# Three visits of TensorE for two pairs of heads, in a linear-attention and two-layer MLP chain

## The chip, the cores and the metric

One core of one Trainium2 chip runs the whole program in one launch. The metric is device time in microseconds, from the start of the program to its end, as the median of several executions. A profiled execution gives a span (first to last instruction) a little shorter than its own device time.

## The reference

```python
# q, k, v, alpha: (B=4, H=8, S=768, D=48), float32
for t in range(S):
    state = alpha[:, :, t, :, None] * state + einsum('bhd,bhe->bhde', k[:, :, t], v[:, :, t])
    y[:, :, t] = einsum('bhd,bhde->bhe', q[:, :, t], state)
x = y as (3072 tokens, 384)
x = relu(x @ w_in) ** 2 @ w_out           # w_in (384, 2048), w_out (2048, 384)
h = x @ w2_in
out = (h * sigmoid(h)) @ w2_out           # same sizes
```

## The kernel before, in words

The sequence is cut in six units of 128 tokens (times four batches: 512 columns). The eight heads make four pairs, so the attention has 24 pairs of work, numbered 0 to 23; pair n belongs to unit n // 4 and its output is needed when the first MLP of that unit begins.

The first MLP runs in 96 steps F, 16 for a unit. A step on TensorE is the first product of step F (nine matmuls of 512 columns into the bank `h_ps[F % 2]`, line L1147) and the second product of step F - 2 (nine matmuls into `z_ps`, L1161). Each product is three matmuls for one float32 product, since operands are split in a high and a low part. ScalarE then makes relu, its rounded square and its square (L1454, L1457, L1460), VectorE the low part (`low_g`, L1841). The attention of the pairs of later units is laid beside these steps by a table written out by hand: `stage_step(kind, n)` names the step in which pair n has each of its stages, and `beside(F)` lists what step F carries.

The stages of a pair n >= 4 (128 tokens cut in two halves of 64):

- **A** (VectorE only): alpha is transposed (`a_turn`, L1685), scanned backward and forward into products of decays (`a_scan` L1713, `a_grow` L1728), sixteen scans in all. ScalarE follows with `bound_decay` (L1364), which reads the result of the scans.
- **KQ** (VectorE only): k and q are transposed (L1685) and scaled (`k_stage` L1746, `q_stage` L1760).
- **S** (TensorE `s_halves`, L1018 and L1029): scores and the transposed k, 64 small matmuls in `job_ps[1]` and `job_ps[2]`. VectorE masks the scores (`s_stage`, L1772), ScalarE copies the transposed k (`kt_copy`, L1384).
- **I** (TensorE `i_halves`, L1051): k times v, 32 small matmuls (16 from pair 20 on). VectorE updates the state (`decay_stage` L1797, `i_stage` L1804, L1806, L1809).
- **Y** (TensorE `y_halves`, L1124 and L1132): the output, 64 small matmuls. ScalarE and VectorE add its two parts (`y_copy` L1398, `y_stage` L1817), SyncE moves it to `x_raw`.

On TensorE a step runs: first product, the stages Y and S, second product, and then stage I, which stands behind it (`behind`). Y of a pair is laid beside S of the next pair, except for the last pair of a unit, whose Y has a step of its own. So two pairs take four visits of the small matmuls, and a Y of its own one more. Where Y borrows a bank of `h_ps`, the next first product waits for `y_copied`.

Each engine carries out its program in the order in which it is written. On VectorE a step F is written in this order: S and Y of step F, KQ of step F, `low_g` of step F, then the A and I of step F. From pair 9 on, pair n has A in step 4n - 21 (pair 9 one later), KQ in 4n - 19, S and I in 4n - 18, Y in the step of the next S. ScalarE has relu, squares, copies of step F and then `bound_decay` for the A of step F - 1.

After step 95 the second MLP follows, with fewer products by a Strassen-like scheme (`product`, L1190; `second_piece`, L1226; `last_product`, L1246). The change doesn't touch it.

Of the kernel before, what the change touches and what calls it, by code (L numbers as in the profile page):

```python
# [153 lines left out]

def beside_scores(n):

    return n >= PAIRS and n % PAIRS < PAIRS - 1


def stage_step(kind, n):  # L160

    if kind == "Y" and beside_scores(n):
        return stage_step("S", n + 1)
    if n < 2 * PAIRS:
        return {"A": 1, "KQ": 2 if n == PAIRS else 3, "S": 4, "I": 4, "Y": 5}[kind] + 3 * (n - PAIRS)
    if n == 2 * PAIRS:
        return {"A": 13, "KQ": 14, "S": 16, "I": 16, "Y": 17}[kind]
    return {"A": -20 if n == 2 * PAIRS + 1 else -21, "KQ": -19, "S": -18, "I": -18, "Y": -16}[kind] + 4 * n
# [8 lines left out]
def behind(kind, n):  # L177

    return kind == "I"

# [34 lines left out]
def beside(step):  # L215

    jobs = BESIDE.get(step, []) if isinstance(step, int) and step >= 0 else []
    return sorted(jobs, key=lambda j: ("Y", "S", "I", "A", "KQ").index(j[0]))

# [44 lines left out]
def build(nc, q, k, v, alpha, w1_in, w1_out, w2_in, w2_out, out):  # L264
    z_dram = nc.dram_tensor("z_scratch", (UNITS, DM, UT), F32, kind="Internal").ap()
    ctx = ExitStack()
    with ctx:
# [18 lines left out]
        with ExitStack() as one:  # L286
# [5 lines left out]
            kp_t = sb("kp_t", [P, BATCH, P], F32, one)  # L292
            y_sb = [sb(f"y_sb{i}", [ROWS, UT], F32, one) for i in range(2)]
            state = sb("state", [ROWS, PAIRS, BATCH, 64], F32, one)
# [122 lines left out]
        grouped = {n: [x[:].rearrange("p b (c d) -> p b c d", c=GROUP)[:, :, :, 0:32] for x in nat_sb[n]] for n in "akq"}  # L417
        kp = [x[0:ROWS] for x in kp_sb]
        rest = [x[:, 0:SCANS // 2].rearrange("r (b t) -> r b t", b=BATCH)[:, :, 0:P + 1] for x in decay]
        grown = [x[:, SCANS // 2:].rearrange("r (b t) -> r b t", b=BATCH)[:, :, 0:P + 1] for x in decay]  # L420
# [43 lines left out]
        def later_y(n):  # L464

            return (h_ps[(stage_step("Y", n) - 1) % 2][:] if beside_scores(n) else job_ps[2], job_ps[0])
        half_i = (job_ps[2], job_ps[1])

        half_score = [x[:].rearrange("s b t -> s (b t)")[:, 0:BATCH * HALF] for x in score]
        half_state = [x[0:ROWS].rearrange("s b t -> s (b t)")[:, BATCH * HALF:BATCH * (HALF + HD)] for x in score]  # L470
# [137 lines left out]
        def _(sp):  # L608
# [36 lines left out]

            def repack_halves(p):
                for row, kk, to, n in repack_pieces(p):
                    h, r = divmod(row, 64)
                    for i, cols in enumerate((slice(0, UT // 2), slice(UT // 2, UT))):
                        sp.dma_start(x_raw[to:to + n, kk, cols], y_sb[p % 2][64 * i + r:64 * i + r + n, h * UT // 2:(h + 1) * UT // 2]  # L650
                                     ).then_inc(y_moved[p % 2], 16)

            def stage(kind, n):
                more = n + 2 <= LASTP
                if kind == "A" and more:
                    load_nat("a", n + 2)
                if kind in ("K", "KQ") and more:
                    load_nat("k", n + 2)
                if kind in ("Q", "KQ") and more:
                    load_nat("q", n + 2)  # L660
                if kind == "Y":
                    if n % PAIRS == 0:

                        wait(sp, x_lo_made, KD * (n // PAIRS))
                    wait(sp, y_copied, y_count(n + 1))
                    repack_halves(n % PAIRS)
                    if more:
                        load_v(n + 2)
# [284 lines left out]
        def _(pe):  # L953
# [37 lines left out]
            def s_stage(n):  # L991
# [4 lines left out]
                wait(pe, s_copied, 2 * min(n, PAIRS - 1))  # L996
                if n > PAIRS and not beside_scores(n - 1):
                    wait(pe, y_copied, y_count(n))
                if n > PAIRS and has_state(n - 1):
                    wait(pe, state_made, n - PAIRS)  # L1000
# [40 lines left out]
            def i_halves(n):  # L1041

                wait(pe, kt_copied, n + 1)
                v_loaded(n)

                wait(pe, masked, 2 * (n + 1))
                for b in range(BATCH):
                    for h, cols in ((0, slice(0, 64)), (1, head_rows(1))):
                        for half in (0, 1) if has_state(n) else (0,):
                            tokens = slice(half * HALF, (half + 1) * HALF)  # L1050
                            last = nc.tensor.matmul(half_i[half][cols, b * HD:(b + 1) * HD], kp_t[tokens, b, cols],  # L1051
                                                    v_tile(n)[tokens, b, h, :], start=True, stop=True, skip_group_check=True)
                last.then_inc(i_made, 1)
# [49 lines left out]
            def y_halves(n):  # L1103
# [7 lines left out]
                if n > PAIRS:  # L1111
                    wait(pe, y_copied, y_count(n))
                if beside_scores(n):
                    wait(pe, act_made, stage_step("Y", n))
                v_flat = v_tile(n).rearrange("t b h d -> t (b h d)")

# [10 lines left out]
                for h in (0, 1):  # L1127
                    for b in (0, 2, 1, 3):
                        for half in (0, 1):
                            tokens, at = slice(half * HALF, (half + 1) * HALF), (2 * b + h) * HD  # L1130
                            out_cols, cols = to(half, b, BATCH + 2 * h + b % 2)
                            last = nc.tensor.matmul(out_cols, v_flat[tokens, at:at + cols],  # L1132
                                                    half_score[h][tokens, b * HALF:(b + 1) * HALF],
                                                    start=True, stop=True, skip_group_check=True)
# [127 lines left out]
            for F in range(STEPS):  # L1262
# [3 lines left out]
                for kind, n in beside(F - 1):  # L1266
                    if kind == "Y" and beside_scores(n):
                        pe.wait_ge(y_copied, y_count(n + 1))
                first_product(u, u % 2, f, win_hi, win_lo, TILES[-1:] if F < 2 else TILES)
                if F == 0:  # L1270
# [85 lines left out]
        def _(act):  # L1356
# [31 lines left out]
            def y_copy(n):  # L1388
                y_slot_free(n // PAIRS, n % PAIRS)
                wait(act, y_made, n + 1)  # L1390
                if n < PAIRS:
                    nc.scalar.activation(y_sb[n % 2][:], first_y[0:ROWS, :], ACT.Copy).then_inc(y_copied, 1)
                    return

                if beside_scores(n):
                    to = y_sb[n % 2][:].rearrange("p (c k t) -> p k c t", c=BATCH, k=2)
                    for k in (0, 1):
# [3 lines left out]
                    return  # L1401
                nc.scalar.activation(y_sb[n % 2][:].rearrange("p (c k t) -> p k c t", c=BATCH, k=2),
                                     y_ps[0:ROWS, :].rearrange("p (k x) -> p k x", k=2)[:, :, UT // 2:].rearrange(
# [277 lines left out]
        def _(dve):  # L1681
# [6 lines left out]
            def a_turn(n):  # L1688

                wait(dve, y_made, n - 1)  # L1690
                turn("a", n, kp_sb[n % 2][:])
# [71 lines left out]
            def s_stage(n):  # L1763
                wait(dve, y_made, n)
                wait(dve, s_made, n + 1)
# [4 lines left out]
                for h in (0, 1):  # L1770
                    if n >= PAIRS:
                        nc.vector.tensor_tensor(half_score[h].rearrange("s (b t) -> s b t", b=BATCH),  # L1772
                                                job_ps[1 + h][:, 0:BATCH * HALF].rearrange("s (b t) -> s b t", b=BATCH),
# [6 lines left out]
            def i_parts(n):  # L1780
                p = n % PAIRS
                first, second = (x.rearrange("d (b e) -> d b e", b=BATCH) for x in half_state)
                factors = [half_rest[n % 2][:, half::2, 0:1].to_broadcast([ROWS, BATCH, HD]) for half in (0, 1)]
                sums = [x[0:ROWS, 0:BATCH * HD].rearrange("d (b e) -> d b e", b=BATCH) for x in half_i]
                return n - PAIRS, state[:, p, :, 0:HD], first, second, factors, sums
# [25 lines left out]
            def y_stage(n):  # L1811

                wait(dve, within_copied, n - PAIRS + 1)
                if beside_scores(n):
                    for k in (0, 1):
                        to = y_sb[n % 2][:, k * UT // 2:(k + 1) * UT // 2]
                        last = nc.vector.tensor_tensor(to, later_y(n)[k][0:ROWS, 0:UT // 2], to, ALU.add)  # L1817
                    last.then_inc(y_copied, 1)
                    return
                sums = y_sb[n % 2][:].rearrange("p (h x) -> p h x", h=2)  # L1820
                nc.vector.tensor_tensor(sums, y_ps[0:ROWS, :].rearrange("p (h x) -> p h x", h=2)[:, :, 0:UT // 2], sums,
# [95 lines left out]
            for F in range(STEPS):  # L1917
                u, f = divmod(F, NF)
                jobs_here = beside(F)
                for kind, n in jobs_here:  # L1920
                    if kind == "S":
                        s_stage(n)
                for kind, n in jobs_here:
                    if kind == "Y" and beside_scores(n):
                        y_stage(n)
# [16 lines left out]
                for kind, n in jobs_here:  # L1942
                    if kind == "I":
                        decay_stage(n)
# [3 lines left out]
                for kind, n in jobs_here:  # L1948
                    if kind == "I":
                        i_stage(n)  # L1950
# [4 lines left out]
                for kind, n in jobs_here:  # L1955
                    if kind == "Y" and n != 2 * PAIRS - 1 and not beside_scores(n):
                        y_stage(n)
# [144 lines left out]
```

## Time and profile before

| what | value |
|---|---|
| median of three executions | 874.49 us (872.96 to 875.09) |
| the profiled execution, its own time | 872.96 us |
| its span | 871.1 us |
| TensorE busy | 857.6 us, 98% |
| VectorE busy | 544.1 us, 62% |
| ScalarE busy | 436.1 us, 50% |
| granted TensorE clock | 1.00 |

The span lies 1.9 us within the time of its own execution. TensorE is idle for 13.5 us of it (871.1 less 857.6), 3.9 us of these before its first instruction. Steps 16 to 79, in which pairs 8 to 23 are worked, lie between about 107 and 422 us.

### The profile page before, as it was taken

The numbers are of one execution on the slowest core, as the hardware profiler recorded it, in microseconds if no ns is written. First come the engines' busy times: TensorE is split into PE (matmuls) and PEld (weight loads), VectorE is DVE, ScalarE is ACT, GpSimd is POOL, SyncE is SP. The second block draws the span as 40 slices with busy tenths as digits, with TensorE's granted clock in tenths as the row PEclk, the third lists the DMA queues.
The fourth block names the chain that finished last, engine by engine and source line by source line (L and its number), as shares of the span: only waits on it lengthen the run. The fifth ranks groups of instructions, "written<-read, shape, count | busy, mean of one in ns | idle before, by whom it ended". The sixth has DMA issues, their size and how long they took to land.

```text
span 871.1 us, 17668 instructions
## 1 busy us (share of the span) xinstructions
PE 857.6 (98%) x6834; PEld 708.1 (81%) x6834; DVE 544.1 (62%) x1087; ACT 436.1 (50%) x785; POOL 106.4 (12%) x127
## 2 busy tenths in 40 slices
PE   7999999999999999999999999999999999999998
PEld 6778778888888888888888888888888888888898
DVE  7789877777667667773435556556754446766620
ACT  5765644555445445544567644446434335554410
POOL 3463300000000000000454003003030003000000
PEclk9999999999999999999999999999999999999999
DMA  8884453334333333300412352000230000110010
GB/s 172 233 236 108 101 133 71 82 70 107 76 84 106 75 75 70 104 20 25 158 38 67 60 111 72 0 1 1 53 94 0 1 1 2 36 37 1 1 49 29
DMA packets 134204, 60.04 MB, mean 69 GB/s; under 512 B 81824, under 2 KB 129312, under 8 KB 134112
## 3 DMA queue, kind: packets, MB, share of 16 engines
q1 hardware_dynamic: 130800, 58.14, 27.1%
q8 instruction: 56, 0.92, 0.5%
q10 hardware_dynamic: 3312, 0.69, 0.4%
q14 instruction: 36, 0.29, 0.1%
HBM read 45.02 MB, written 9.44 MB: 63 GB/s over the span
## 4 chain that ended last, share of the span: by engine, by line
PE 95%; DVE 2%; issue 1%; ACT 1%; SPq 1%; DMA 1%; DVEq 0%; ACTq 0%
PE h_ps L1147 22%; PE z_ps L1161 22%; PE h_ps L1190 21%; PE z_ps L1226 11%; PE jobs L1226 7%; PE jobs L1246 3%; PE jobs L1051 1%; PE jobs L1018 1%; PE jobs L1029 1%; PE h_ps L1246 1%; PE h_ps L1124 1%; PE h_ps L1132 1%; DVE decay L1728 1%; PE jobs L1124 0%; PE z_ps L1089 0%
## 5 line engine op out<-in xcount | busy, mean ns | idle before, releaser
L1454 ACT ACTIVATE g<-h_ps 128x512 f32<-128x512 f32 x96 | 57.1, 595 | 160.1 <-PE h_ps L1147 158.0
L1548 ACT ACTIVATE sum<-sum 128x512 f32<-128x512 f32 x96 | 60.5, 630 | 137.8 <-DVE sum L1902 111.4
L1841 DVE TENSOR_TENSOR g_lo<-g,g_hi 128x512 fp32r<-128x512 f32 x96 | 68.7, 717 | 85.9 <-ACT g L1460 85.9
L1902 DVE TENSOR_TENSOR sum<-h_ps,sum 128x512 f32<-128x512 f32 x120 | 82.9, 691 | 57.7 <-PE h_ps L1190 55.1
L1147 PE MATMUL h_ps<-x_hi,win_hi 128*128 128x512 f32 x288 | 114.9, 399 | 2.1 <-DVE x_lo L1833 1.3
L1161 PE MATMUL z_ps<-g_hi,wout_hi 128*128 128x512 f32 x282 | 112.8, 400 | 0.0
L1147 PE MATMUL h_ps<-x_lo,win_hi 128*128 128x512 f32 x288 | 112.3, 390 | 0.0
L1147 PE MATMUL h_ps<-x_hi,win_lo 128*128 128x512 f32 x288 | 112.2, 390 | 0.0
L1161 PE MATMUL z_ps<-g_hi,wout_lo 128*128 128x512 f32 x282 | 110.1, 390 | 0.0
L1161 PE MATMUL z_ps<-g_lo,wout_hi 128*128 128x512 f32 x282 | 110.0, 390 | 0.0
L1190 PE MATMUL h_ps<-s_hi,t_hi 128*128 128x512 f32 x264 | 103.0, 390 | 0.2 <-DVE sum L1902 0.2
L1190 PE MATMUL h_ps<-s_lo,t_hi 128*128 128x512 f32 x264 | 102.7, 389 | 0.0
L1190 PE MATMUL h_ps<-s_hi,t_lo 128*128 128x512 f32 x264 | 102.7, 389 | 0.0
L1897 DVE TENSOR_TENSOR ring_lo<-sum,ring_hi 128x512 fp32r<-128x512 f32 x80 | 57.5, 719 | 63.3 <-ACT ring_hi L1561 63.3
L1147 PEld LDWEIGHTS h_ps<-x_hi,win_hi 128*128 128x128 f32 x288 | 54.0, 188 | 15.0 <-DVE x_lo L1833 1.5
L1147 PEld LDWEIGHTS h_ps<-x_hi,win_lo 128*128 128x128 f32 x288 | 54.1, 188 | 11.5
L1147 PEld LDWEIGHTS h_ps<-x_lo,win_hi 128*128 128x128 f32 x288 | 54.1, 188 | 10.3
L1161 PEld LDWEIGHTS z_ps<-g_hi,wout_hi 128*128 128x128 f32 x282 | 52.9, 188 | 11.7
L1161 PEld LDWEIGHTS z_ps<-g_hi,wout_lo 128*128 128x128 f32 x282 | 52.9, 188 | 11.4
L1457 ACT ACTIVATE g_hi<-g 128x512 fp32r<-128x512 f32 x96 | 60.7, 632 | 3.1
L1161 PEld LDWEIGHTS z_ps<-g_lo,wout_hi 128*128 128x128 f32 x282 | 53.0, 188 | 10.3
L1460 ACT ACTIVATE g<-g 128x512 f32<-128x512 f32 x96 | 59.1, 616 | 0.0
(177 smaller groups left out, 1577.1 us busy)
## 6 DMA issues: line engine op xcount, KB each, us to landing
z_scratch<-z_sb SPq DMA_DIRECT2D x18, 256.0 KB, 2.8
pre<-z_scratch SPq DMA_DIRECT2D x18, 256.0 KB, 3.9
v_sb<-in_v SPq DMA_DIRECT2D x44, 96.0 KB, 2.6
out_x<-z_stage SPq DMA_DIRECT2D x80, 48.0 KB, 1.7
nat_a<-in_alpha SPq DMA_DIRECT2D x40, 88.0 KB, 2.2
nat_k<-in_k SPq DMA_DIRECT2D x40, 88.0 KB, 2.3
nat_q<-in_q SPq DMA_DIRECT2D x40, 88.0 KB, 2.2
nat_a<-in_alpha SPq DMA_DIRECT2D x40, 80.0 KB, 2.3
```

The source lines that it names most:

```text
L1147: last = nc.tensor.matmul(h_ps[f % 2][:], w[:, f, tile(kk)], x[par][:, kk, :], start=(kk == TILES[0] and n == 0), stop=(kk == TILES[-1] an ...
L1161: last = nc.tensor.matmul(z_ps[m][:], w[:, f, tile(m)], x, start=(f == 0 and n == 0), stop=(f == NF - 1 and n == 2), skip_group_check=True)
L1190: last = nc.tensor.matmul(bank[:], w[j][:, tile(t)], y[:, x, :], start=(c == 0 and k == 0), stop=(c == len(FACTORS[r]) - 1 and k == 2))
L1226: last = nc.tensor.matmul(pair_bank(t, m), w[f][:, tile(m)], x, start=(first and c == 0), stop=(final and c == 2), skip_group_check=True)
L1246: last = nc.tensor.matmul(token_ps[b][:, 0:DM], x[:, tile(b)], w[f][:], start=(f == 0 and n == 0), stop=(f == NF - 1 and n == 2))
L1454: nc.scalar.activation(g[f % 2][:], h_ps[f % 2][:], ACT.Relu).then_inc(act_made, 1)
L1457: nc.scalar.activation(high, g[f % 2][:], ACT.Copy if second else ACT.Square).then_inc(g_hi_made, 1)
L1460: nc.scalar.activation(g[f % 2][:], g[f % 2][:], ACT.Square).then_inc(g_made, 1)
L1548: nc.scalar.activation(at[:], at[:], ACT.Silu).then_inc(silu_made, 1)
L1841: nc.vector.tensor_tensor(low, g[f % 2][:], high.bitcast(F32), ALU.subtract).then_inc(g_lo_made, 1)
L1897: nc.vector.tensor_tensor(low, s_b[TILE_IN[i]][:], high.bitcast(F32), ALU.subtract).then_inc(tile_lo_made, 1)
L1902: nc.vector.tensor_tensor(to[:], h_ps[(PRODUCTS * n + r) % 2][:], other[:], ALU.add).then_inc(summed, 1)
```

## The change

The diff below does the following from pair 8 on ("coupled" pairs).

- Pairs 8 and 9, 10 and 11, and so on are couples. The first of a couple has its S beside Y of the pair before; its I is laid beside S of the second (in front of it, and no longer behind the second product); its Y is laid beside I of the second. So a couple has three visits.
- The steps are new. For units 3 to 5 a couple begins at step `base`: A of the first at base - 4, A of the second at base - 2, KQ of the first at base - 1, S of the first and Y of the pair before at base, KQ of the second at base + 1, I of the first and S of the second at base + 3, Y of the first and I of the second at base + 5 (base + 4 where base is a unit's step 12). base is 36, 44, 52, 60 and 68. Pairs 8 to 13 have a table of their own, with their S in steps 16, 19, 22, 25, 28 and 31.
- I of a first pair goes to the bank of `h_ps` that Y borrows elsewhere, and to `job_ps[0]`; the next first product waits for `first_added`, and VectorE does its state update ahead of `s_stage`. Y of every coupled pair but the last borrows a bank of `h_ps`.
- All coupled outputs go to one buffer, `y_sb[0]`, and the masked scores of second pairs to the memory of the other (`y_tiles[1]`). So `y_copy` waits for the output of the pair before to be moved.
- A few waits of A and S on VectorE are for earlier events than before (`kt_made` and `y_made` of earlier pairs), since the Y of a pair comes later than its successor's S.

```diff
+COUPLED = 8
+def coupled(n):
+    return n >= COUPLED
+def beside_others(n):
+    return n != LASTP if coupled(n) else n >= PAIRS and n % PAIRS < PAIRS - 1 and n + 1 != COUPLED
+def sums_first(n):
+    return coupled(n) and n % 2 == 0
+def couple_step(kind, n):
+    first = n - n % 2
+    if first < 14:
+        at = {8: {"A": 13, "KQ": 14, "S": 16, "I": 19, "Y": 20}, 9: {"A": 16, "KQ": 17, "S": 19, "I": 20, "Y": 22},
+              10: {"A": 19, "KQ": 21, "S": 22, "I": 25, "Y": 26}, 11: {"A": 22, "KQ": 24, "S": 25, "I": 26, "Y": 28},
+              12: {"A": 25, "KQ": 27, "S": 28, "I": 31, "Y": 32}, 13: {"A": 28, "KQ": 29, "S": 31, "I": 32, "Y": 36}}
+        return at[n][kind]
+    base = 4 * first - 20
+    outputs = 4 if base % NF == 12 else 5
+    if n % 2 == 0:
+        return base + {"A": -4, "KQ": -1, "S": 0, "I": 3, "Y": outputs}[kind]
+    return base + {"A": -2, "KQ": 1, "S": 3, "I": outputs, "Y": 7 if n == LASTP else 8}[kind]
...
 def behind(kind, n):
-    return kind == "I"
+    return kind == "I" and not coupled(n)
...
-    return sorted(jobs, key=lambda j: ("Y", "S", "I", "A", "KQ").index(j[0]))
+    return sorted(jobs, key=lambda j: ("Y", "I", "S", "A", "KQ").index(j[0]))
+def y_slot(n):
+    return 0 if coupled(n) else n % 2
...
+        def half_i(n):
+            if sums_first(n):
+                return h_ps[(stage_step("I", n) - 1) % 2][:], job_ps[0]
+            return job_ps[2], job_ps[1]
+        def half_score(n):
+            if coupled(n) and n % 2:
+                return [y_tiles[1][:, h * BATCH * HALF:(h + 1) * BATCH * HALF] for h in (0, 1)]
...
+                if sums_first(n):
+                    pe.wait_ge(act_made, stage_step("I", n))
+                    pe.wait_ge(y_copied, y_count(n))
...
+                if sums_first(n) and has_state(n):
+                    pe.wait_ge(state_made, n - PAIRS + 1)
...
-                    if kind == "Y" and beside_scores(n):
+                    if kind == "Y" and beside_others(n):
                         pe.wait_ge(y_copied, y_count(n + 1))
+                    if kind == "I" and sums_first(n):
+                        pe.wait_ge(first_added, n - PAIRS + 1)
...
             def y_copy(n):
                 y_slot_free(n // PAIRS, n % PAIRS)
+                if n > COUPLED:
+                    wait(act, y_moved[(n + 1) % 2], moved((n + 1) // PAIRS, (n + 1) % PAIRS))
...
             def a_turn(n):
-                wait(dve, y_made, n - 1)
+                if coupled(n):
+                    wait(dve, kt_made, n - 1)
+                else:
+                    wait(dve, y_made, n - 1)
...
             def s_stage(n):
-                wait(dve, y_made, n)
+                wait(dve, y_made, n - 1 if n > COUPLED else n)
+                if n == COUPLED + 1:
+                    wait(dve, y_moved[n % 2], moved(n // PAIRS, n % PAIRS))
...
                 jobs_here = beside(F)
+                for kind, n in jobs_here:
+                    if kind == "I" and sums_first(n):
+                        decay_stage(n)
+                        i_stage(n)
                 for kind, n in jobs_here:
                     if kind == "S":
                         s_stage(n)
```

## Rows read from the trace of the kernel before

**Rows 1.** The page: span, busy time by engine, chain that ended last.

```profile
span 871.1 us, 17668 instructions
...
PE 857.6 (98%) x6834; PEld 708.1 (81%) x6834; DVE 544.1 (62%) x1087; ACT 436.1 (50%) x785; POOL 106.4 (12%) x127
...
PE 95%; DVE 2%; issue 1%; ACT 1%; SPq 1%; DMA 1%; DVEq 0%; ACTq 0%
```

**Rows 2.** The timeline of TensorE, 390 to 410 us: start us, duration us, instruction.

```profile
390.40 0.39 PE L1147 MATMUL h_ps<-x_hi,win_lo 128*128 128x512 f32 x1
...
394.48 0.39 PE L1147 MATMUL h_ps<-x_hi,win_lo 128*128 128x512 f32 x1
...
395.74 0.67 PE L1018 MATMUL jobs<-qp,kp 48*64 48x64 f32 x32
...
397.13 0.39 PE L1161 MATMUL z_ps<-g_lo,wout_hi 128*128 128x512 f32 x1
...
398.74 0.39 PE L1161 MATMUL z_ps<-g_hi,wout_lo 128*128 128x512 f32 x1
...
400.00 0.40 PE L1147 MATMUL h_ps<-x_lo,win_hi 128*128 128x512 f32 x1
...
405.70 0.39 PE L1147 MATMUL h_ps<-x_hi,win_lo 128*128 128x512 f32 x1
...
407.44 0.39 PE L1161 MATMUL z_ps<-g_lo,wout_hi 128*128 128x512 f32 x1
```

**Rows 3.** The timeline of TensorE at step 18, with the idle time.

```profile
120.10 0.39 PE L1147 MATMUL h_ps<-x_hi,win_lo 128*128 128x512 f32 x1
...
122.89 0.69 PE L1018 MATMUL jobs<-qp,kp 48*64 48x64 f32 x32 [1.33 <-issue]
```

**Rows 4.** The timeline of VectorE, steps 16 to 18.

```profile
112.17 0.68 DVE L1841 TENSOR_TENSOR g_lo<-g,g_hi 128x512 fp32r<-128x512 f32 x1
...
115.01 0.36 DVE L1809 TENSOR_TENSOR state<-jobs,score 112x192 f32<-112x192 f32 x1
...
117.11 2.05 DVE L1728 TENSOR_TENSOR_SCAN decay<-kp,decay,floor 112x64 f32<-112x64 f32 x8
...
122.10 0.69 DVE L1760 TENSOR_TENSOR qp<-w_ring,decay 112x512 f32<-112x512 f32 x1
```

**Rows 5.** The timeline of VectorE around pair 15, steps 39 to 42.

```profile
228.48 0.69 DVE L1841 TENSOR_TENSOR g_lo<-g,g_hi 128x512 fp32r<-128x512 f32 x1 [2.90 <-ACT g L1460]
...
232.16 2.05 DVE L1728 TENSOR_TENSOR_SCAN decay<-kp,decay,floor 112x64 f32<-112x64 f32 x8
234.13 0.66 DVE L1841 TENSOR_TENSOR g_lo<-g,g_hi 128x512 fp32r<-128x512 f32 x1
234.71 1.08 DVE L1685 STREAM_TRANSPOSE kp<-nat_k 128x512 f32<-128x512 f32 x1
...
237.57 0.69 DVE L1760 TENSOR_TENSOR qp<-w_ring,decay 112x512 f32<-112x512 f32 x1
...
241.79 0.41 DVE L1817 TENSOR_TENSOR y_sb<-h_ps,y_sb 112x256 f32<-112x256 f32 x1
242.12 0.41 DVE L1817 TENSOR_TENSOR y_sb<-jobs,y_sb 112x256 f32<-112x256 f32 x1
```

**Rows 6.** The timeline of TensorE, last first-product matmul of step 42.

```profile
238.48 0.39 PE L1147 MATMUL h_ps<-x_hi,win_lo 128*128 128x512 f32 x1
```

**Rows 7.** The timeline of ScalarE in the same stretch.

```profile
234.24 1.07 ACT L1364 ACTIVATE w_ring<-decay 112x1040 bf16<-112x1040 f32 x1 [1.72 <-DVE decay L1728]
...
235.31 0.58 ACT L1454 ACTIVATE g<-h_ps 128x512 f32<-128x512 f32 x1
...
238.90 0.60 ACT L1454 ACTIVATE g<-h_ps 128x512 f32<-128x512 f32 x1 [1.82 <-PE h_ps L1147]
...
240.85 0.38 ACT L1398 ACTIVATE y_sb<-jobs 112x256 f32<-112x256 f32 x1
```

**Rows 8.** DMA issues: KB each, median us to landing.

```profile
x_raw<-y_sb SPq DMA_DIRECT2D x60, 48.0 KB, 2.0
```

More of the change, by code:

```diff
@@ L152, in outs @@
     return 256 * units if units < UNITS else 256 * (units - 1) + LAST_OUT
-def beside_scores(n):
-    return n >= PAIRS and n % PAIRS < PAIRS - 1
+COUPLED = 8
[17 more added lines that the diff above has]
+    return base + {"A": -2, "KQ": 1, "S": 3, "I": outputs, "Y": 7 if n == LASTP else 8}[kind]
 def stage_step(kind, n):
-    if kind == "Y" and beside_scores(n):
+    if coupled(n):
+        return couple_step(kind, n)
+    if kind == "Y" and beside_others(n):
         return stage_step("S", n + 1)
@@ L292, in build @@
             kp_t = sb("kp_t", [P, BATCH, P], F32, one)
-            y_sb = [sb(f"y_sb{i}", [ROWS, UT], F32, one) for i in range(2)]
+            y_tiles = [sb(f"y_sb{i}", [P, UT], F32, one) for i in range(2)]
             state = sb("state", [ROWS, PAIRS, BATCH, 64], F32, one)
@@ L418, in build @@
         kp = [x[0:ROWS] for x in kp_sb]
+        y_sb = [x[0:ROWS] for x in y_tiles]
         rest = [x[:, 0:SCANS // 2].rearrange("r (b t) -> r b t", b=BATCH)[:, :, 0:P + 1] for x in decay]
@@ L464, in later_y @@
         def later_y(n):
-            return (h_ps[(stage_step("Y", n) - 1) % 2][:] if beside_scores(n) else job_ps[2], job_ps[0])
-        half_i = (job_ps[2], job_ps[1])
-        half_score = [x[:].rearrange("s b t -> s (b t)")[:, 0:BATCH * HALF] for x in score]
+            return (h_ps[(stage_step("Y", n) - 1) % 2][:] if beside_others(n) else job_ps[2], job_ps[0])
+        def half_i(n):
[5 more added lines that the diff above has]
+                return [y_tiles[1][:, h * BATCH * HALF:(h + 1) * BATCH * HALF] for h in (0, 1)]
+            return [x[:].rearrange("s b t -> s (b t)")[:, 0:BATCH * HALF] for x in score]
         half_state = [x[0:ROWS].rearrange("s b t -> s (b t)")[:, BATCH * HALF:BATCH * (HALF + HD)] for x in score]
@@ L644, in repack, with repack_halves @@
                     sp.dma_start(x_raw[to:to + n, kk, :], y_sb[p % 2][row:row + n, :]).then_inc(y_moved[p % 2], 16)
-            def repack_halves(p):
+            def repack_halves(pair):
+                p, y = pair % PAIRS, y_sb[y_slot(pair)]
                 for row, kk, to, n in repack_pieces(p):
@@ L649, in repack_halves @@
                     for i, cols in enumerate((slice(0, UT // 2), slice(UT // 2, UT))):
-                        sp.dma_start(x_raw[to:to + n, kk, cols], y_sb[p % 2][64 * i + r:64 * i + r + n, h * UT // 2:(h + 1) * UT // 2]
+                        sp.dma_start(x_raw[to:to + n, kk, cols], y[64 * i + r:64 * i + r + n, h * UT // 2:(h + 1) * UT // 2]
                                      ).then_inc(y_moved[p % 2], 16)
@@ L665, in stage @@
                     wait(sp, y_copied, y_count(n + 1))
-                    repack_halves(n % PAIRS)
+                    repack_halves(n)
                     if more:
@@ L996, in s_stage @@
                 wait(pe, s_copied, 2 * min(n, PAIRS - 1))
-                if n > PAIRS and not beside_scores(n - 1):
+                if n > PAIRS and not beside_others(n - 1):
                     wait(pe, y_copied, y_count(n))
-                if n > PAIRS and has_state(n - 1):
+                if n > PAIRS and has_state(n - 1) and not sums_first(n - 1):
                     wait(pe, state_made, n - PAIRS)
@@ L1050, in i_halves @@
                             tokens = slice(half * HALF, (half + 1) * HALF)
-                            last = nc.tensor.matmul(half_i[half][cols, b * HD:(b + 1) * HD], kp_t[tokens, b, cols],
+                            last = nc.tensor.matmul(half_i(n)[half][cols, b * HD:(b + 1) * HD], kp_t[tokens, b, cols],
                                                     v_tile(n)[tokens, b, h, :], start=True, stop=True, skip_group_check=True)
@@ L1112, in y_halves @@
                     wait(pe, y_copied, y_count(n))
-                if beside_scores(n):
+                if beside_others(n):
                     wait(pe, act_made, stage_step("Y", n))
+                if sums_first(n) and has_state(n):
+                    pe.wait_ge(state_made, n - PAIRS + 1)
                 v_flat = v_tile(n).rearrange("t b h d -> t (b h d)")
@@ L1132, in y_halves @@
                             last = nc.tensor.matmul(out_cols, v_flat[tokens, at:at + cols],
-                                                    half_score[h][tokens, b * HALF:(b + 1) * HALF],
+                                                    half_score(n)[h][tokens, b * HALF:(b + 1) * HALF],
                                                     start=True, stop=True, skip_group_check=True)
@@ L1266, in _ @@
                 for kind, n in beside(F - 1):
-                    if kind == "Y" and beside_scores(n):
+                    if kind == "Y" and beside_others(n):
                         pe.wait_ge(y_copied, y_count(n + 1))
+                    if kind == "I" and sums_first(n):
+                        pe.wait_ge(first_added, n - PAIRS + 1)
                 first_product(u, u % 2, f, win_hi, win_lo, TILES[-1:] if F < 2 else TILES)
@@ L1393, in y_copy @@
                     return
-                if beside_scores(n):
-                    to = y_sb[n % 2][:].rearrange("p (c k t) -> p k c t", c=BATCH, k=2)
+                if beside_others(n):
+                    to = y_sb[y_slot(n)][:].rearrange("p (c k t) -> p k c t", c=BATCH, k=2)
                     for k in (0, 1):
@@ L1401, in y_copy @@
                     return
-                nc.scalar.activation(y_sb[n % 2][:].rearrange("p (c k t) -> p k c t", c=BATCH, k=2),
+                nc.scalar.activation(y_sb[y_slot(n)][:].rearrange("p (c k t) -> p k c t", c=BATCH, k=2),
                                      y_ps[0:ROWS, :].rearrange("p (k x) -> p k x", k=2)[:, :, UT // 2:].rearrange(
@@ L1688, in a_turn @@
             def a_turn(n):
-                wait(dve, y_made, n - 1)
+                if coupled(n):
+                    wait(dve, kt_made, n - 1)
+                else:
+                    wait(dve, y_made, n - 1)
                 turn("a", n, kp_sb[n % 2][:])
@@ L1771, in s_stage @@
                     if n >= PAIRS:
-                        nc.vector.tensor_tensor(half_score[h].rearrange("s (b t) -> s b t", b=BATCH),
+                        nc.vector.tensor_tensor(half_score(n)[h].rearrange("s (b t) -> s b t", b=BATCH),
                                                 job_ps[1 + h][:, 0:BATCH * HALF].rearrange("s (b t) -> s b t", b=BATCH),
@@ L1783, in i_parts @@
                 factors = [half_rest[n % 2][:, half::2, 0:1].to_broadcast([ROWS, BATCH, HD]) for half in (0, 1)]
-                sums = [x[0:ROWS, 0:BATCH * HD].rearrange("d (b e) -> d b e", b=BATCH) for x in half_i]
+                sums = [x[0:ROWS, 0:BATCH * HD].rearrange("d (b e) -> d b e", b=BATCH) for x in half_i(n)]
                 return n - PAIRS, state[:, p, :, 0:HD], first, second, factors, sums
@@ L1813, in y_stage @@
                 wait(dve, within_copied, n - PAIRS + 1)
-                if beside_scores(n):
+                if beside_others(n):
                     for k in (0, 1):
-                        to = y_sb[n % 2][:, k * UT // 2:(k + 1) * UT // 2]
+                        to = y_sb[y_slot(n)][:, k * UT // 2:(k + 1) * UT // 2]
                         last = nc.vector.tensor_tensor(to, later_y(n)[k][0:ROWS, 0:UT // 2], to, ALU.add)
@@ L1819, in y_stage @@
                     return
-                sums = y_sb[n % 2][:].rearrange("p (h x) -> p h x", h=2)
+                sums = y_sb[y_slot(n)][:].rearrange("p (h x) -> p h x", h=2)
                 nc.vector.tensor_tensor(sums, y_ps[0:ROWS, :].rearrange("p (h x) -> p h x", h=2)[:, :, 0:UT // 2], sums,
@@ L1923, in _ @@
                 for kind, n in jobs_here:
-                    if kind == "Y" and beside_scores(n):
+                    if kind == "Y" and beside_others(n):
                         y_stage(n)
@@ L1942, in _ @@
                 for kind, n in jobs_here:
-                    if kind == "I":
+                    if kind == "I" and not sums_first(n):
                         decay_stage(n)
@@ L1948, in _ @@
                 for kind, n in jobs_here:
-                    if kind == "I":
+                    if kind == "I" and not sums_first(n):
                         i_stage(n)
@@ L1955, in _ @@
                 for kind, n in jobs_here:
-                    if kind == "Y" and n != 2 * PAIRS - 1 and not beside_scores(n):
+                    if kind == "Y" and n != 2 * PAIRS - 1 and not beside_others(n):
                         y_stage(n)
```

## The prediction

> **What bounds the kernel now.** I read the page first. TensorE is busy for 857.6 of 871.1 us and holds 95% of the chain that ended last [rows 1]. So what counts is what TensorE runs, and each moment for which it waits. Then its timeline. Call T(F) the start of the last matmul of the first product of step F. A step without attention takes 394.48 - 390.40 = 4.08 us for 18 matmuls, 0.227 us each [rows 2]. A visit's cost is the time from the last large matmul before it to the second large one after it, less two intervals of 0.227. Y and S together (128 small matmuls) take 397.13 - 394.48 - 0.45 = 2.20 us; Y alone (64) 407.44 - 405.70 - 0.45 = 1.29 us; I alone 400.00 - 398.74 - 0.45 = 0.81 us [rows 2]. From the first two, 64 small matmuls cost 0.91 us and a visit has a fixed part of 1.29 - 0.91 = 0.38 us. (I, with 32, should be 0.38 + 0.46 = 0.84, which is near 0.81.) The third view is VectorE's timeline, since S on TensorE needs the scaled q of its pair. Before the change TensorE waits for it once among the pairs from 8 on: at step 18, S of pair 9 starts at 122.89, right after VectorE ended q at 122.10 + 0.69 = 122.79 [rows 3, 4].
>
> **Part 1, fewer visits.** Before, pairs 8 to 23 have 16 visits with S (12 of them with Y), 16 with I, 4 with Y alone: 36. After, eight couples have three each and the last Y one: 25. The small matmuls are the same in number. 11 x 0.38 = 4.2 us less. Bounds: 0 if the joint visits drain between their kinds as they do toward the large ones (nothing in the Y and S visit says so), 4.2 if not. I take 4.2.
>
> **Part 2, the wait at step 18.** S of a pair starts 395.74 - 394.48 = 1.26 us after T when Y stands ahead of it [rows 2]. At step 18 it started at 122.89 in place of 120.10 + 1.26 = 121.36 [rows 3]: 1.53 us lost. The cause is that A of pair 9 is in step 16, KQ in 17, S in 18. After, that S is in step 19 and VectorE has a step more. 1.5 us less.
>
> **Part 3, S of the first of a couple.** Here the change moves work into the pattern that cost time at step 18. From base 36 on, A of the second pair is at base - 2 and KQ of the first at base - 1; VectorE runs in order, so KQ of the first stands behind the sixteen scans of the second, and S of the first is due at base. The chain before, for pair 15, is A at S - 3: T(39) is 238.48 less three steps, 226.24. `low_g` starts at 228.48, when ScalarE has the square, the scans end at 232.16 + 2.05 = 234.21 (T(39) + 7.97), `low_g` of the next step takes 234.71 - 234.13 = 0.58, q ends at 237.57 + 0.69 = 238.26, that is 0.22 before T(42) [rows 5, 6]. With A one step later, all this moves by 4.08, less the one `low_g` that then comes behind KQ: q ends at T - 0.22 + 4.08 - 0.58 = T + 3.28. S wants to start at T + 1.26 and starts 0.10 after q [rows 3, 4]. The wait is 3.38 - 1.26 = 2.12 us, at each of steps 36, 44, 52, 60 and 68. TensorE's program is in order too, so the second product stands behind S and nothing hides this.
>
> **Part 4, ScalarE late by its own read of the scans.** In steps 32, 48 and 64 the A of the next couple's first pair shares the step with Y and I. VectorE then ends the y sums at about T + 3.5 (below), and from `low_g` through decay, turn, I and scans it takes 117.11 + 2.05 - 112.17 = 6.99 us [rows 4]: T + 10.5. Two steps on, T has grown by 4.08 + 1.74 + 4.08 = 9.90 (1.74 is a visit of 96 small matmuls, 0.38 + 96 x 0.0142), so the scans end at T + 0.6 of steps 34, 50 and 66. `bound_decay` waits for them and stands ahead of relu; the next relu starts 235.31 - 234.24 = 1.07 us after it began [rows 7], at T + 1.7 in place of T + 0.42 (238.90 against 238.48) [rows 6, 7]. That makes `low_g` and A of the second pair 1.3 us later, in just the step base - 2. So the wait is 2.12 + 1.3 = 3.4 us at steps 36 and 52, and 3.0 at 68, where I of pair 21 has no state update (0.36 us less [rows 4]). Together 3.4 + 3.4 + 3.0 + 2 x 2.12 = 14.0 us.
>
> **Part 5, Y of the first of a couple.** The next first product waits for `y_copied`. ScalarE ends its copies at 240.85 + 0.38 = 241.23, T + 2.75 [rows 6, 7]; VectorE's two sums take 242.12 + 0.41 - 241.79 = 0.74 [rows 5]. So they end at about T + 3.5. The next first product is due at T + 0.23 + 2.04 + 1.74 = T + 4.0, so the new visit of Y and I stalls nothing where VectorE is free. At steps 41 and 57 it isn't: A of the next pair sits one step earlier, and its scans end at T + 7.97 - 4.08 = T + 3.9, the sums at T + 4.6 or 4.7. 0.7 us lost at each, 1.4 in all (0 if the scans came half a microsecond sooner). The last couple (Y at 73) has no A before it.
>
> **What costs nothing.** I of the first ahead of S of the second: its first sum is made some 1.3 us after T (visit entry 0.31, 32 matmuls 0.46, one sum of 0.36 as in rows 4), and the first product wants it at T + 4.0; the cover is S and the second product, and without them it would cost about 1 us a couple. The move of Y ahead of the next y copy: the closest are steps 20 and 22, 26 and 28, where the sums end at T(20) + 3.5 and ScalarE comes to the next copy at T(22) + 2.1, T(20) + 12; 8 us for the waits and issues of SyncE and moves that land in 2.0 us [rows 8]. The loads for pairs n + 2 are issued at the same stages as before and have six steps or more. In unit 2 with its three steps a pair no KQ stands right behind another pair's A and before its own S: KQ at 17, 21, 24, 27 and 29 leaves S at 19, 22, 25, 28 and 31 a q that is ready. The moved waits are for events that lie steps back.
>
> **The sum.** -4.2 - 1.5 + 14.0 + 1.4 = +9.7 us. Against the profiled execution's own time: 872.96 + 9.7 = 882.7. That execution was the fastest of three; the median lies 1.5 above, and gives 884.2.
>
> **Rivals.**
> 1. *ScalarE's part does not come* (VectorE reaches the scans sooner than I sum up): 14.0 becomes 5 x 2.12 = 10.6, the time 880.8. For it: 1.3 us hang on several small terms. Against it: relu has already been delayed in this way in the kernel before, when the scans ended at 234.21 [rows 5, 7]. 0.15.
> 2. *Faster: the waits at S stay away*, and the saved visits stand: 874.5 - 5.7 = 868.8. It decides once the five waits and the two of part 5 fall under 5.7 us together, some 1 us a couple, so q would have to end over 1 us sooner than I have it. For it: TensorE is 98% busy, so all that it drops is gained. Against it: step 18 shows the same three steps with its wait [rows 3, 4]. 0.10, of which 0.02 for a balance within 0.3%. By the Trainium skill's page "TensorE: Matmul & The Clock Gate", section "Architectural detail", the queues of ScalarE and VectorE are strictly first in, first out; by that rule this rival has no way to come, and the trace agrees, with q of pair 9 ended 0.10 us before its S.
> 3. *Joint visits save nothing*: 888.4, Y, I and S each paying 0.38. 0.06.
> 4. *The clock falls after the longer waits.* The granted clock is full over the whole span before, but the longest wait between two matmuls in the list of waits is 1.33 us, that of step 18 [rows 3]. If three waits of some 3 us each brought the lower level for a step, a step of 4.08 us at half speed would cost 4.1 more: up to 12 us, 896. The same page's section "Why this matters for your kernels" warns of idle gaps between bursts of matmuls, after which the clock goes to its lower level; no run here has shown it. 0.06.
>
> **How the numbers follow.** My forecast has 0.63. The time is that of the forecast, 884. Lower end 878: rival 1 with part 5 at zero is 879.4, and a little for shorter waits. Upper end 890: rival 3 with the spread of the three executions. Outside lie rival 2 and most of rival 4, under 2 in 10. A measurement here can tell about 0.3% (2.6 us) from no change. Slower by more: 0.63 + 0.15 + 0.06 + 0.06 = 0.90, of which I give 0.02 to a shortfall of all terms at once; faster 0.08, within 0.04.
>
> **What the changed kernel's profile would show.** 25 visits instead of 36, with the small matmuls of a Y and I visit at 1.7 us. No idle before S of pair 9. Before L1018's successor in the source, idle at steps 36, 44, 52, 60 and 68 of 2.1 or 3.4 us, each ended by VectorE's scaled q, with VectorE busy without a gap through scans, k and q. Relu late by 1.3 us in steps 34, 50 and 66. The first product waiting at steps 42 and 58 for y sums. I am wrong if TensorE is not idle at those five steps, or if another wait exceeds them.

## The result and the profile after

The changed kernel takes 889.48 us (median of six, 887.13 to 895.95); the kernel before, measured beside it, 873.72. The ratio is 1.0189 (95% interval 1.0161 to 1.0216): slower, by more than was forecast. The forecast was 884 with an upper end of 890; the ratio applied to the 874.49 us on which it was made gives 891.0, beyond that end.

The page of the changed kernel, with the granted clock in 40 slices of the span:

```profile
span 887.0 us, 17687 instructions
...
PE 862.5 (97%) x6834; PEld 714.2 (81%) x6834; DVE 544.8 (61%) x1090; ACT 436.5 (49%) x788; POOL 106.1 (12%) x127
...
PEclk9999999999999899989999999999999999999999
...
PE 83%; DVE 8%; issue 4%; ACT 3%; SPq 1%; DMA 1%; DVEq 0%; ACTq 0%
```

The span has grown by 15.9 us. TensorE's busy time has grown too, from 857.6 to 862.5 us with the same 6834 matmuls [rows 1], though there are fewer visits; and its share of the chain fell from 95 to 83%, with VectorE at 8% in place of 2%. The granted clock has two slices below full.

The list of TensorE's waits (us in total, times, longest):

```profile
PE jobs L1062 <- issue: 12.0, 5, 2.8
...
PE h_ps L1196 <- DVE y_sb L1875: 0.8, 2, 0.4
```

Five waits before S where there was one, and two for y sums.

The timeline of TensorE at step 52:

```profile
291.98 0.39 PE L1196 MATMUL h_ps<-x_hi,win_lo 128*128 128x512 f32 x1
...
296.28 1.13 PE L1062 MATMUL jobs<-qp,kp 48*64 48x64 f32 x32 [2.84 <-issue]
...
298.17 0.79 PE L1210 MATMUL z_ps<-g_hi,wout_hi 128*128 128x512 f32 x1
298.76 0.63 PE L1210 MATMUL z_ps<-g_lo,wout_hi 128*128 128x512 f32 x1
299.19 0.63 PE L1210 MATMUL z_ps<-g_hi,wout_lo 128*128 128x512 f32 x1
```

The last large matmul of the first product starts at 291.98, S at 296.28, in place of 293.24: 3.04 us lost. The idle time of 2.84 us is 0.2 less than that, so the five waits with 12.0 us of idle time cost 13.0 us. Behind the wait the small matmuls and the large ones are slow: 0.43 us from 298.76 to 299.19, where rows 2 have 0.23.

At step 44 the wait is shorter, and the clock falls later:

```profile
249.79 0.39 PE L1196 MATMUL h_ps<-x_hi,win_lo 128*128 128x512 f32 x1
...
253.20 0.69 PE L1062 MATMUL jobs<-qp,kp 48*64 48x64 f32 x32 [1.94 <-issue]
...
254.84 0.62 PE L1210 MATMUL z_ps<-g_hi,wout_lo 128*128 128x512 f32 x1
255.25 0.63 PE L1210 MATMUL z_ps<-g_hi,wout_hi 128*128 128x512 f32 x1
...
258.24 0.40 PE L1196 MATMUL h_ps<-x_lo,win_hi 128*128 128x512 f32 x1
258.48 0.40 PE L1196 MATMUL h_ps<-x_hi,win_lo 128*128 128x512 f32 x1
```

S comes at 253.20, 2.15 us late. The large matmuls are at full pace at first, then start 0.41 us apart from 254.84 on, and 0.24 again from 258.24.

The same with the granted clock, in stretches of the changed kernel (us; busy us of TensorE, its weight loads, VectorE, ScalarE and GpSimd with counts; granted clock; DMA share; GB/s):

```profile
291.00:296.00 5.00, 2.44 (x71) 1.79 (x69) 4.93 (x11) 3.24 (x7) 0.00 (x0) 0.98 0.27 64
296.00:302.00 6.00, 5.72 (x73) 4.88 (x74) 4.28 (x9) 0.59 (x2) 0.00 (x0) 0.50 0.38 95
337.00:341.00 4.00, 2.06 (x103) 1.60 (x105) 3.87 (x5) 3.22 (x7) 0.00 (x0) 1.00 0.39 92
341.00:345.00 4.00, 4.00 (x58) 3.37 (x48) 3.15 (x7) 0.49 (x1) 0.00 (x0) 1.00 0.39 96
```

After the wait of step 52 the granted clock is 0.50, its level of 1.2 GHz, for the whole stretch from 296 to 302 us, while TensorE is busy for 5.72 of 6 us. After the wait of step 60 (337 to 341) it stays at 1.00, the level of 2.4 GHz.

What the lower clock cost can be read from the start of S to the first matmul of the next step's second product:

```profile
260.10 0.39 PE L1210 MATMUL z_ps<-g_hi,wout_hi 128*128 128x512 f32 x1
...
304.48 0.39 PE L1210 MATMUL z_ps<-g_hi,wout_hi 128*128 128x512 f32 x1
...
340.44 0.69 PE L1062 MATMUL jobs<-qp,kp 48*64 48x64 f32 x32 [1.94 <-issue]
...
345.73 0.39 PE L1210 MATMUL z_ps<-g_hi,wout_hi 128*128 128x512 f32 x1
```

At step 60, with a full clock, this takes 345.73 - 340.44 = 5.29 us; at step 44 it takes 260.10 - 253.20 = 6.90, which is 1.6 more; at step 52 it takes 304.48 - 296.28 = 8.20, and at step 68 8.21, which is 2.9 more each. Together that is 7.4 us in this execution. Step 36, with the same idle time as step 52 (2.84 us), took 5.29 and lost nothing by its clock.

VectorE and ScalarE from step 48 to 52:

```profile
277.35 0.69 DVE L1899 TENSOR_TENSOR g_lo<-g,g_hi 128x512 fp32r<-128x512 f32 x1
...
282.01 2.05 DVE L1784 TENSOR_TENSOR_SCAN decay<-kp,decay,floor 112x64 f32<-112x64 f32 x8
...
286.96 0.69 DVE L1899 TENSOR_TENSOR g_lo<-g,g_hi 128x512 fp32r<-128x512 f32 x1 [2.32 <-ACT g L1513]
...
290.65 2.05 DVE L1784 TENSOR_TENSOR_SCAN decay<-kp,decay,floor 112x64 f32<-112x64 f32 x8
292.62 1.10 DVE L1738 STREAM_TRANSPOSE kp<-nat_k 128x512 f32<-128x512 f32 x1
...
295.49 0.69 DVE L1816 TENSOR_TENSOR qp<-w_ring,decay 112x512 f32<-112x512 f32 x1
```

```profile
284.10 1.07 ACT L1415 ACTIVATE w_ring<-decay 112x1040 bf16<-112x1040 f32 x1 [0.69 <-DVE decay L1784]
...
285.17 0.58 ACT L1507 ACTIVATE g<-h_ps 128x512 f32<-128x512 f32 x1
```

Pair 18's scans end at 284.06, `bound_decay` runs at 284.10 and relu of step 50 at 285.17. Only then comes `low_g` of step 50 (286.96), A of pair 19 with scans to 292.70, and without a gap KQ of pair 18, until 296.18. S starts at 296.28, 0.10 later: the same distance as in rows 3 and 4.

The visit of Y and I at step 48, and the wait for y sums at the end of step 41, both in the changed kernel:

```profile
273.89 0.39 PE L1196 MATMUL h_ps<-x_hi,win_lo 128*128 128x512 f32 x1
...
276.08 0.39 PE L1210 MATMUL z_ps<-g_lo,wout_hi 128*128 128x512 f32 x1
```

```profile
238.90 0.39 PE L1210 MATMUL z_ps<-g_hi,wout_lo 128*128 128x512 f32 x1
239.69 0.50 PE L1196 MATMUL h_ps<-x_hi,win_hi 128*128 128x512 f32 x1 [0.40 <-DVE y_sb L1875]
```

The visit of Y and I at step 48 costs 276.08 - 273.89 - 0.45 = 1.74 us, as summed. The next first product at step 42 starts 0.79 us after the last matmul in place of 0.23, and 0.11 more is lost in its first matmuls: 0.7 us in all.

### The profile page after: what moved, and what is told of

The parts are those of the page before. It is cut to its first block, busy times and chain, and to the rows that moved or that the text cites. A ratio compares the mean times of both kernels' runs of the same rounds, so it can differ in the third digit from the quotient of the medians.

```text
span 887.0 us, 17687 instructions
## 1 busy us (share of the span) xinstructions
PE 862.5 (97%) x6834; PEld 714.2 (81%) x6834; DVE 544.8 (61%) x1090; ACT 436.5 (49%) x788; POOL 106.1 (12%) x127
## 4 chain that ended last, share of the span: by engine, by line
PE 83%; DVE 8%; issue 4%; ACT 3%; SPq 1%; DMA 1%; DVEq 0%; ACTq 0%
PE h_ps L1239 20%; PE z_ps L1210 17%; PE h_ps L1196 17%; PE z_ps L1275 11%; PE jobs L1275 7%; PE jobs L1295 3%; DVE decay L1784 3%; DVE decay L1769 2%; DVE kp L1738 2%; PE jobs L1062 1%; PE jobs L1073 1%; PE h_ps L1295 1%; ACT g L1507 1%; ACT g L1513 1%; DVE kp L1802 1%
## 5 line engine op out<-in xcount | busy, mean ns | idle before, releaser
L1210 PE MATMUL z_ps<-g_hi,wout_hi 128*128 128x512 f32 x282 | 115.4, 409 | 0.0
L1210 PE MATMUL z_ps<-g_hi,wout_lo 128*128 128x512 f32 x282 | 112.2, 398 | 0.0
L1210 PE MATMUL z_ps<-g_lo,wout_hi 128*128 128x512 f32 x282 | 111.9, 397 | 0.0
```

Of the source, the lines that this page charges most:

```text
L1210: last = nc.tensor.matmul(z_ps[m][:], w[:, f, tile(m)], x, start=(f == 0 and n == 0), stop=(f == NF - 1 and n == 2), skip_group_check=True)
```

## The experiments

Theory 1 was that VectorE's order makes the waits at S (A of the second pair ahead of KQ of the first, both behind what ScalarE released late), and that the granted clock falls because TensorE idles there. Theory 2 was that joint visits, or the waits that the couples add, lower the clock or cost time themselves.

**A of the second pair later (second_later).**

```diff
-    return base + {"A": -2, "KQ": 1, "S": 3, "I": outputs, "Y": 7 if n == LASTP else 8}[kind]
+    return base + {"A": 0, "KQ": 2, "S": 3, "I": outputs, "Y": 7 if n == LASTP else 8}[kind]
```

> The couples with A of the second pair at base (not base - 2) and its KQ at base + 2 (not base + 1), so that KQ of the first stands behind no scans. Theory 1 (the waits at S of the first come from the order on VectorE, and the clock falls because of them): the five waits (13.0 us in the profile of the changed kernel) and the stretches at the lower clock (about 7.4 us of delay) go, the two waits for y sums (1.4 us) stay: some 869 us, granted clock 1.00. Theory 2 (the clock falls because of the joint visits themselves): the waits go, the lower clock stays, about 876 us.

Measured: 868.97 us, ratio to the kernel before 0.9943 (0.9921 to 0.9964), granted clock 1.00. The waits at S are not in its list; what waits beside the steps is

```profile
PE h_ps L1196 <- DVE y_sb L1875: 0.8, 2, 0.4
```

Two numbers in one table make the changed kernel 20 us faster and turn a loss into a gain. All of the loss hung on where A of the second pair stands, with its KQ one step behind its old place, and theory 2's clock at joint visits is out: the visits are all there, at full clock.

**A of the first pair earlier (first_earlier).**

```diff
-        return base + {"A": -4, "KQ": -1, "S": 0, "I": 3, "Y": outputs}[kind]
+        return base + {"A": -5, "KQ": -1, "S": 0, "I": 3, "Y": outputs}[kind]
```

> The couples with A of the first pair at base - 5 (beside S of the couple before) in place of base - 4, the rest as in the changed kernel. Theory 1: relu is no longer late in steps base - 2, so the waits at steps 36, 52 and 68 fall from about 3.0 to 2.1 us, like those at 44 and 60; the waits for y sums (1.4 us) go; 886 us if the clock falls as often, 878 us if it doesn't fall after the shorter waits. A rival for the longer waits (DMA or the z copies at the unit's step 1) would leave them at 3.0.

Measured: 883.90 us, ratio 1.0116 (1.0090 to 1.0142). The waits, and the clock in four stretches (two with the wait of steps 36 and 44, and what follows each):

```profile
PE jobs L1062 <- issue: 9.7, 5, 1.9
```

```profile
208.00:213.00 5.00, 3.06 (x133) 2.47 (x131) 4.21 (x6) 3.34 (x7) 0.00 (x0) 0.97 0.22 51
213.00:217.00 4.00, 4.00 (x14) 3.21 (x12) 3.69 (x8) 0.49 (x1) 0.00 (x0) 0.62 0.59 132
250.50:255.00 4.50, 2.57 (x131) 2.07 (x129) 3.85 (x5) 3.20 (x7) 0.00 (x0) 1.00 0.44 100
255.00:259.00 4.00, 4.00 (x23) 3.29 (x18) 3.67 (x8) 0.49 (x1) 0.00 (x0) 1.00 0.38 89
```

All five waits are alike now, 1.9 us idle each. Relu of step 50 starts at 283.38, 0.42 us after the last matmul of its first product at 282.96, so it is late no more. So the longer waits at 36, 52 and 68 did come from ScalarE, which read the first pair's scans ahead of relu. The time lies between the two that were expected: the clock fell after two of the five waits (0.62 from 213 to 217 us), and stayed full after the others.

**Both moves (both_moved).** Both diffs above together.

> Both moves together. Theory 1: no wait of TensorE is left beside S and Y, and what is left are 11 visits fewer (4.0 us) and the wait of step 18 (1.5 us) gone: 868 us, faster than the kernel before by 0.6%. If joint visits save nothing, about 872; if the joint visits bring the lower clock, 875 or more.

Measured: 867.86 us (867.57 to 870.08), ratio 0.9933 (0.9916 to 0.9949). TensorE's waits at the first product, and step 52, where S starts 1.28 us after the last large matmul:

```profile
PE h_ps L1196 <- DVE x_lo L1891: 0.9, 2, 0.7
...
PE h_ps L1196 <- DVE y_sb L1875: 0.3, 1, 0.3
```

```profile
285.44 0.39 PE L1196 MATMUL h_ps<-x_hi,win_lo 128*128 128x512 f32 x1
...
286.72 0.49 PE L1062 MATMUL jobs<-qp,kp 48*64 48x64 f32 x18
```

This beats both the kernel before and the changed one. Its median is the lowest of all, but second_later (868.97, 867.83 to 870.66) can't be told from it by times.

**The wait filled with matmuls (filled).** S starts as late as before, but TensorE works in the waits: `FILL` is 8, so eight matmuls of 512 columns run in front of each S that waited.

```diff
             def s_stage(n):
+                if coupled(n) and n % 2 == 0 and n >= 14:
+                    wait(pe, y_copied, y_count(n - 1))
+                    wait(pe, state_made, min(n - PAIRS, 4 * PAIRS))
+                    wait(pe, masked, 2 * n)
+                    wait(pe, kt_copied, n)
+                    for i in range(FILL):
+                        nc.tensor.matmul(job_ps[1][:], win_hi[:, 0, 0:P], x_hi[0][:, 0, :], start=True, stop=True,
+                                         skip_group_check=True)
                 wait(pe, k_scaled, n + 1)
```

> The changed kernel with eight matmuls of 512 columns put in front of S of pairs 14, 16, 18, 20 and 22, that write a bank which S overwrites; so TensorE is busy for 1.8 us of each wait. The waits stay as long as time goes. Theory 1: the granted clock stays full, since idling made it fall, and the time falls by the 7.4 us that the lower clock cost, to about 882 us. Theory 2: the clock falls as before and the time stays at 889.

Measured: 881.10 us (880.93 to 882.32), ratio 1.0079 (1.0060 to 1.0099). Step 52 of this kernel on TensorE's timeline, and the clock in and after it:

```profile
290.15 0.39 PE L1205 MATMUL h_ps<-x_hi,win_lo 128*128 128x512 f32 x1
...
291.55 2.11 PE L1044 MATMUL jobs<-x_hi,win_hi 128*128 128x512 f32 x8
294.47 0.69 PE L1071 MATMUL jobs<-qp,kp 48*64 48x64 f32 x32 [0.80 <-issue]
```

```profile
290.00:295.00 5.00, 4.20 (x111) 3.12 (x112) 4.90 (x9) 3.35 (x7) 0.00 (x0) 1.00 0.34 72
295.00:301.00 6.00, 6.00 (x67) 5.02 (x60) 5.09 (x9) 1.50 (x3) 0.00 (x0) 1.00 0.35 86
```

S starts 294.47 - 290.15 - 1.26 = 3.06 us late, as before (3.04), but the clock stays at 1.00. So work without use, 40 matmuls of it, makes the program 889.48 - 881.10 = 8.4 us faster. This is what the lower clock cost, give or take a microsecond or so: the two medians weren't measured side by side, their ratios to the kernel before (1.0189 and 1.0079) put it at 9.6 us, the two profiled executions (888.62 and 881.06) at 7.6, and the sum over three steps of the changed kernel's trace gave 7.4.

**A later in the kernel before (a_later_alone).** No couples at all; only A of pairs 10 to 23 is one step later.

```diff
-    return {"A": -20 if n == 2 * PAIRS + 1 else -21, "KQ": -19, "S": -18, "I": -18, "Y": -16}[kind] + 4 * n
+    return {"A": -20, "KQ": -19, "S": -18, "I": -18, "Y": -16}[kind] + 4 * n
```

> The kernel before, without couples, with A of pairs 10 to 23 one step later (S - 2 in place of S - 3). Theory 1 (A at S - 2 alone makes VectorE late for S): 14 waits before S, of 2.1 us where Y stands ahead of it, some 2.5 to 3 where S stands alone, 31 us in all; some of them bring the lower clock, at 2.4 us each, so 905 us with a full clock and up to 925 without. If the waits come from the couples (their banks, their order of visits, their extra waits), the time stays near 874.

Measured: 920.73 us, ratio 1.0557 (1.0537 to 1.0577), mean granted clock 0.979.

```profile
PE jobs L1018 <- issue: 30.9, 15, 2.3
```

Fourteen new waits stand beside the one of step 18, all of 2.1 to 2.3 us, also where S stands alone and 2.5 to 3 were expected. They are 29.6 us of idle time, some 32.4 us with 0.2 more lost at each; the kernel is 920.73 - 874.13 = 46.6 us longer. By this estimate 14 us are left for the lower clock, which followed ten of them: 1.4 us each, where 2.4 were expected. Neither the couples nor their added waits are needed for the loss: two steps from A to S are enough.

**KQ of the first pair ahead of A of the second (kq_first).**

```diff
-        return base + {"A": -4, "KQ": -1, "S": 0, "I": 3, "Y": outputs}[kind]
+        return base + {"A": -4, "KQ": -2, "S": 0, "I": 3, "Y": outputs}[kind]
```

> The changed kernel with KQ of the first pair one step earlier, in base - 2, where it stands ahead of A of the second in VectorE's order. Theory 1: no wait before S is left, but the scans of the second end in step base, 1.3 or 2.4 us after T, and hold back relu on ScalarE, the copy of y and its sums, so the first product of base + 1 waits 0.9 us at steps 45 and 61 and 2.0 us at 37, 53 and 69. With the 1.4 us of the other y waits: 877 us at a full clock. A rival, that only S of the first is at stake, gives 869.

Measured: 874.88 us, ratio 1.0027 (1.0011 to 1.0043), granted clock 1.00. The waits for y sums, and ScalarE at step 52 (T is 287.81):

```profile
PE h_ps L1196 <- DVE y_sb L1875: 5.7, 7, 1.4
```

```profile
289.66 1.07 ACT L1415 ACTIVATE w_ring<-decay 112x1040 bf16<-112x1040 f32 x1 [3.72 <-DVE decay L1784]
...
290.73 0.58 ACT L1507 ACTIVATE g<-h_ps 128x512 f32<-128x512 f32 x1
```

The wait at S is gone and has turned into one for y sums, by the path that was expected: relu comes at 290.73, T + 2.9 in place of T + 0.4, since the scans of the second pair ended late. With 1.4 us of idle time at most it was shorter than the 2.0 us that I had summed, and the time came out 2 us below the 877 expected. Against second_later, this order of the same VectorE work loses some 6 us at the y sums, but nothing by the clock: after waits this short it didn't fall.

**Step 18 alone (step18_alone).**

```diff
+    if n == 2 * PAIRS + 1:
+        return {"A": 16, "KQ": 17, "S": 19, "I": 19, "Y": 22}[kind]
     if n == 2 * PAIRS:
```

> The kernel before with S and I of pair 9 (and Y of pair 8) in step 19 in place of 18, no other change. Theory 1: the one wait of 1.33 us goes, and the time falls by 1.5 us, less than these rounds can tell; the rest of the 5.5 us that the version with both moves gained is then due to the 11 visits. If the time falls by 5 us, the visits save nothing.

Measured: 871.88 us, ratio 0.9982 (0.9969 to 0.9995), by the ratio 1.6 us less (0.4 to 2.7). S of pair 9 now starts at

```profile
124.26 0.39 PE L1149 MATMUL h_ps<-x_hi,win_lo 128*128 128x512 f32 x1
...
125.54 0.68 PE L1020 MATMUL jobs<-qp,kp 48*64 48x64 f32 x32
```

1.28 us after T, with no wait. Against this kernel the version with both moves is 0.9933 / 0.9982 = 0.9951 of the time, 4.3 us less, and it has 11 visits fewer: 0.39 us a visit. The two ratios were measured apart, and their intervals together leave 2.4 to 6.1 us, or 0.2 to 0.6 a visit; a saving of nothing lies outside.

## Why the prediction was wrong in size, step by step

- **Part 1, the visits: right.** 4.2 us forecast; 4.3 us (2.4 to 6.1) between step18_alone and both_moved, and a Y and I visit of 1.74 us. Rival 3, that joint visits save nothing, is out.
- **Part 2, step 18: right.** 1.5 forecast; alone the move is worth 1.6 (0.4 to 2.7), and S of pair 9 no longer waits.
- **Part 3, the wait at S of the first of a couple: right.** 2.12 forecast, 2.15 at step 44. The chain read from the kernel before, moved by one step less one `low_g`, gave it within 0.03 us, and q's distance to S was again 0.10.
- **Part 4, ScalarE late: mechanism right, size off.** 1.3 us forecast for steps 36 and 52; 3.04 - 2.15 = 0.9 at step 52. From `low_g` to the end of the scans VectorE took 284.06 - 277.35 = 6.71 us, not 6.99: the row that I took had short idle times in it, while the y sums overlapped the start. Relu came at T(50) + 1.35 rather than + 1.7 (T(50) is 291.98 less two steps). At step 68 the wait was 2.7 us in place of 3.0. Waits in all: 13.0 in place of 14.0.
- **Part 5, y sums: right**, 0.7 at steps 41 and 57. The waits that I had put at nothing stayed at nothing.
- **The step that failed is rival 4, "the clock falls after the longer waits".** I held it apart at 0.06 and priced it at 12 us, and my sum and range went without it, because the trace of before had no such wait. It was a term of the sum. In the changed kernel's profile the granted clock fell to 0.50 at three of the five waits: for 3.4 us after step 44 (254.84 to 258.24), and for some 6.8 us each at steps 52 and 68, the first 0.4 us of these still within the wait. That cost 7.4 us in the profile and 8.4 by the medians against the filled kernel. Nor did it go by length as the rival had it: it spared step 36, with one of the two longest waits, and took step 44, with one of the two shortest.

With the terms as measured, -4.3 - 1.6 + 13.0 + 1.4 + 7.4 = +15.9 us, against 887.0 - 871.1 = 15.9 between the two profiled spans; that they agree so closely is in part luck, since the first two terms are known to a microsecond or two. With 8.4 for the clock the sum is 16.9, against 889.48 - 873.72 = 15.8 between the medians. The forecast without the clock was 9.7. All that I had named as signs of being wrong stayed away: TensorE was idle at the five steps, and no other wait in steps 16 to 79 was longer. They asked only for waits, and not for the pace of the matmuls behind them. With the clock's term as the runs measured it, the forecast would have been some 892, and the 884 of a full clock its lower case.

By the Trainium skill's page "TensorE: Matmul & The Clock Gate", section "Why this matters for your kernels", gaps without matmuls bring the lower clock back, and the changed kernel's trace shows it at three of its five gaps. The page warns of longer gaps than any of these, the longest of which was 2.84 us; here the clock also fell after one of 1.94 us (step 44), and the measurement decides.

## What to carry to other kernels

When work is moved on an engine with a fixed order, write down what then stands ahead of each due instruction, with its duration: the place of one pair's scans, with its k and q, decided between 0.6% faster and 1.9% slower, and the chain of the old trace gave the simple wait within 0.03 us and the one with ScalarE late in it within 0.4. A new wait of TensorE of about 2 us or more is not priced by its length alone, since the slow matmuls behind it can cost as much again; where a wait can't be avoided, matmuls without use in it can pay. When a schedule is made denser, check the engine that feeds TensorE for the step before the due one, and then the engine that feeds that.

## What the runs showed of the hardware

- The granted clock fell at idle gaps between small matmuls of 1.94, 2.49 and 2.84 us, and not at each of them: in one profile 2.84 us at step 36 left it full and 1.94 at step 44 did not. Why the one and not the other, no run here shows. It fell within the wait, or as at step 44 some 1.6 us after work had gone on. In the kernel with A later, ten of the fourteen new waits, of 2.1 to 2.3 us, were followed by a stretch at 0.50.
- Once down, it stayed at 0.50 for 3.4 us in twelve of the fifteen cases in three profiles (the changed kernel, first_earlier, a_later_alone) and for 6.8 us in three, though TensorE was busy all the time from the end of the wait on, at 0.43 us for a matmul of 512 columns instead of 0.23.
- The time of a program on one core spreads with it: six executions of the changed kernel lay 8.8 us apart, with a mean granted clock of 0.992 in the shortest (887.13) and 0.985 in the longest (895.95). By an estimate, 0.007 less in the mean clock over some 890 us is 12.5 us more at 0.50, which costs about half of that, 6 of the 8.8 us. With the waits filled, four executions lay within 1.4 us.
- The waits before S were 1.33 us long at step 18 in the kernel before, and 1.4 at most for y sums in kq_first, and no clock fell behind them. Nothing was measured between these and 1.9 us, and whether the small matmuls of Y ahead of the wait count as work, was not tried.
